# Order of work on ScalarE and VectorE in the experts' first steps and in the last expert's one-pair steps

### What does this kernel compute?

```python
x = attn_out                               # 2304 x 512
P = np.exp(x @ w_gate - (x @ w_gate).max())
for _ in range(8):                         # the normalisation
    P /= P.sum(1, keepdims=True) + 1e-09
    P /= P.sum(0, keepdims=True) + 1e-09
    P *= N / E
for e in range(E):                         # the expert steps
    h = np.maximum(x @ w1[e], 0.0)
    out += P[:, e:e + 1] * (h @ w2[e])
# then: rms norm, silu(xn @ w_gate) * (xn @ w_val) @ w_out
```

### What does the change do?

On ScalarE, step 0 takes its first snap ahead of the copies of the last attention pair. In steps 85 to 88 the fourth relu of the step before and the rounding of the last w1 operand come after the first snap of the step, and the late w2 chunk is rounded after the first relu; VectorE's list follows the same order. In the steps before these, the third add stands ahead of the evacuation of place 4. The eight rounds of the normalisation are spread over steps 5 to 10 by a table, two rounds in steps 7 and 10. In step 1 the first x low parts come before the second add.

```diff
--- before.py
+++ after.py
@@ -202,6 +202,15 @@
 TURN_PLACES = (1, 2, 4, 5)
 
 X_AT = [0, 1, 0]
+
+
+SINK_AT = [(5, 1), (6, 1), (7, 1), (7, 4), (8, 1), (9, 1), (10, 1), (10, 4)]
+assert len(SINK_AT) == SINK_STEPS
+
+
+def alone(s):
+
+    return CYCLE < s <= REST
 
 
 def build(nc, q_loc, k_loc, v_loc, q_str, k_str, v_str, gate_w, stream, rms_g, out):
@@ -867,18 +876,28 @@
                         w1_high(0, o)
             if 5 <= m < 7:
                 w2_high(m - 5)
-        for a in range(2):
-            x_out(MPAIRS - 1, a)
+        def late_w2(s):
+            for g in range(W2_CHUNKS):
+                if w2_step(g) == s and w2_late(g):
+                    w2_high(g)
 
         def moe_step(s):
             f = fetch_of(s)
             fetch = s == last_step(f) and f + 1 < FETCHES
             split = s == first_step(f) and f in SPLITS_LAST
-            for g in range(W2_CHUNKS):
-                if w2_step(g) == s and w2_late(g):
-                    w2_high(g)
+            if not alone(s):
+                late_w2(s)
             snap(s, 0)
+            if alone(s):
+                relu(s - 1, 3)
+                if first_step(f) == s:
+                    w1_high(f, 6)
+            if s == 0:
+                for a in range(2):
+                    x_out(MPAIRS - 1, a)
             relu(s, 0)
+            if alone(s):
+                late_w2(s)
             if s == 1:
                 for o in range(4):
                     x_high(2, o)
@@ -913,9 +932,10 @@
             if fetch:
                 w1_high(f + 1, 4)
                 w1_high(f + 1, 5)
-            relu(s, 3)
-            if fetch:
-                w1_high(f + 1, 6)
+            if not alone(s + 1):
+                relu(s, 3)
+                if fetch:
+                    w1_high(f + 1, 6)
             if split:
                 for n in range(4, NPROD):
                     half_high(f, n)
@@ -1159,8 +1179,8 @@
             if s == 4 and k == 3:
                 dve.wait_ge(plan_exp, 1)
                 sinkhorn_rows()
-            if s - 5 in range(SINK_STEPS // 2) and k in (1, 3):
-                i = 2 * (s - 5) + k // 3
+            if (s, k) in SINK_AT:
+                i = SINK_AT.index((s, k))
                 sinkhorn_cols(i)
                 if i < SINK_STEPS - 1:
                     sinkhorn_rows()
@@ -1174,31 +1194,49 @@
                 if s == SQUARES[p] + 2:
                     norm(p, 1)
 
-        def moe_step(s):
-            f = fetch_of(s)
-            fetch = s == last_step(f) and f + 1 < FETCHES
-            split = s == first_step(f) and f in SPLITS_LAST
+        def late_w2(s):
             for g in range(W2_CHUNKS):
                 if w2_step(g) == s and w2_late(g):
                     w2_low(g)
-            early_x(s)
-            add(s, 0)
-            low(s, 0)
-            evac(s, 0)
-            small_work(s, 0)
+
+        def early_w(s, f, fetch):
             if fetch:
                 w1_low(f + 1, 0)
                 w1_low(f + 1, 1)
             for g in range(W2_CHUNKS):
                 if w2_step(g) == s and not w2_late(g):
                     w2_low(g)
+
+        def moe_step(s):
+            f = fetch_of(s)
+            fetch = s == last_step(f) and f + 1 < FETCHES
+            split = s == first_step(f) and f in SPLITS_LAST
+            if not alone(s):
+                late_w2(s)
+            early_x(s)
+            if alone(s):
+                low(s - 1, 3)
+                if first_step(f) == s:
+                    w1_low(f, 6)
+            add(s, 0)
+            low(s, 0)
+            if alone(s):
+                late_w2(s)
+            evac(s, 0)
+            small_work(s, 0)
+            if s == 1:
+                x_low(2, 0)
+                x_low(2, 1)
+            if not alone(s):
+                early_w(s, f, fetch)
             evac(s, 1)
+            if alone(s):
+                early_w(s, f, fetch)
             small_work(s, 1)
             more_x(s, 0)
+            if s == 1:
+                x_low(2, 2)
             add(s, 1)
-            if s == 1:
-                for o in range(3):
-                    x_low(2, o)
             evac(s, 2)
             small_work(s, 2)
             low(s, 1)
@@ -1217,11 +1255,15 @@
             if fetch:
                 w1_low(f + 1, 4)
                 w1_low(f + 1, 5)
+            if alone(s + 1):
+                add(s, 2)
             evac(s, 4)
-            add(s, 2)
-            low(s, 3)
+            if not alone(s + 1):
+                add(s, 2)
+                low(s, 3)
+            small_work(s, 4)
             evac(s, 5)
-            if fetch:
+            if fetch and not alone(s + 1):
                 w1_low(f + 1, 6)
             if split:
                 for n in range(4, NPROD):
@@ -1498,8 +1540,8 @@
                 pe.wait_ge(row_max, 1)
                 nc.tensor.matmul(misc[1][:, 0:1], ones[0:1, :], top[0:1, 1:2], start=True, stop=True)\
                     .then_inc(max_all, 1)
-            if s - 5 in range(SINK_STEPS // 2) and k in (0, 3):
-                pe.wait_ge(part_ready, 2 * (s - 5) + k // 3 + 1)
+            if (s, k + 1) in SINK_AT:
+                pe.wait_ge(part_ready, SINK_AT.index((s, k + 1)) + 1)
                 nc.tensor.matmul(misc[1][:, 0:E], ones[:], col_part[:], start=True, stop=True).then_inc(cols_done, 1)
             for p in range(TP):
                 if s - SQUARES[p] in (1, 2) and k in TURN_PLACES:
```

### What does the profiler show before the change?

One profiled execution on the slowest core, in us unless ns is written; L12 is line 12 of the kernel. 1 busy time (PEld: TensorE's weight loads), 2 busy tenths in 40 slices (PEclk: granted clock), 3 DMA queues, 4 the chain that ended last, 5 costly groups with the idle time before them and its releaser, 6 DMA issues.

```text
span 2075.1 us, 29005 instructions
## 1 busy us (share of the span) xinstructions
PE 2056.7 (99%) x10873; PEld 1848.4 (89%) x10873; DVE 1339.2 (65%) x2478; ACT 754.2 (36%) x1714; POOL 246.6 (12%) x319
## 2 busy tenths in 40 slices
PE   9999999999999999999999999999999999999999
PEld 7889888998988998898898899899888899999998
DVE  6755766666656666666665666665666777676666
ACT  5642235333333333333333333323343444443332
POOL 1740011011000001101000001100112010010000
PEclk9999999999999999999999999999999999999999
DMA  6400111111111111111111111101110344555553
GB/s 209 140 1 21 44 44 44 44 49 46 52 58 58 44 44 44 44 48 44 54 51 64 44 44 44 44 21 36 57 46 26 115 169 175 191 198 196 197 200 112
DMA packets 107288, 164.00 MB, mean 79 GB/s; under 512 B 8624, under 2 KB 67728, under 8 KB 107152
## 3 DMA queue, kind: packets, MB, share of 16 engines
q1 hardware_dynamic: 107152, 162.15, 23.3%
HBM read 135.38 MB, written 26.74 MB: 78 GB/s over the span
## 4 chain that ended last, share of the span: by engine, by line
PE 95%; DVE 3%; ACT 1%; issue 1%; POOL 0%; DMA 0%; SPq 0%; DVEq 0%; ACTq 0%
PE ps L1399 30%; PE ps L1400 30%; PE ps L1398 30%; PE ps L1353 2%; PE ps L1324 1%; PE ps L1340 1%; DVE acc L1085 1%; PE ps L1315 0%; DVE acc L1081 0%; PE ps L1460 0%; PE ps L1363 0%; DVE wa_lo L1023 0%; PE ps L1482 0%; DVE h_lo L1101 0%; DVE x_lo L1012 0%
## 5 line engine op out<-in xcount | busy, mean ns | idle before, releaser
L1398 PE MATMUL ps<-x_hi,wa_hi 128*128 128x384 f32 x1596 | 538.6, 337 | 8.6 <-ACT h_sum L777 5.9
L1399 PE MATMUL ps<-x_lo,wa_hi 128*128 128x384 f32 x1596 | 537.2, 337 | 0.0
L1400 PE MATMUL ps<-x_hi,wa_lo 128*128 128x384 f32 x1596 | 535.8, 336 | 0.0
L1085 DVE SCALAR_TENSOR_TENSOR acc<-ps,plan,acc 128x512 f32<-128x512 f32 x504 | 375.8, 747 | 152.0 <-PE ps L1400 149.9
L1400 PE MATMUL ps<-w_hi,h_lo 128*128 128x512 f32 x1152 | 456.2, 396 | 0.0
L1399 PE MATMUL ps<-w_lo,h_hi 128*128 128x512 f32 x1152 | 454.4, 394 | 0.0
L1398 PE MATMUL ps<-w_hi,h_hi 128*128 128x512 f32 x1152 | 448.7, 390 | 2.3 <-DVE w_lo L1035 1.4
L1398 PEld LDWEIGHTS ps<-x_hi,wa_hi 128*128 128x128 f32 x1596 | 300.3, 188 | 33.2 <-ACT h_sum L777 8.4
L813 ACT ACTIVATE h_hi<-h_sum 128x384 fp32r<-128x384 f32 x288 | 151.3, 525 | 476.4 <-DVE h_sum L1095 476.4
L1399 PEld LDWEIGHTS ps<-x_lo,wa_hi 128*128 128x128 f32 x1596 | 300.3, 188 | 22.2
L1400 PEld LDWEIGHTS ps<-x_hi,wa_lo 128*128 128x128 f32 x1596 | 300.1, 188 | 0.0
(11 more groups left out here) (137 smaller groups left out, 2210.4 us busy)
## 6 DMA issues: line engine op xcount, KB each, us to landing
raw<-stream SPq DMA_DIRECT2D x180, 256.0 KB, 2.9
wb_hi<-kept_hi SPq DMA_DIRECT2D x18, 896.0 KB, 4.4
wb_lo<-kept_lo SPq DMA_DIRECT2D x18, 896.0 KB, 6.4
wa_hi<-kept_hi SPq DMA_DIRECT2D x17, 896.0 KB, 4.6
wa_lo<-kept_lo SPq DMA_DIRECT2D x17, 896.0 KB, 6.8
half_raw<-stream SPq DMA_DIRECT2D x48, 128.0 KB, 2.6
kept_hi<-half_hi SPq DMA_DIRECT2D x24, 256.0 KB, 2.4
kept_lo<-half_lo SPq DMA_DIRECT2D x24, 256.0 KB, 2.8
```

Of the source, the lines that this page charges most:

```text
L1085: ins = nc.vector.scalar_tensor_tensor(acc[:, tok, :], y, plan[:, tok, e:e + 1], acc[:, tok, :], ALU.mult, ALU.add)
L1398: nc.tensor.matmul(out_ap, a_hi, b_hi, start=first, stop=False, **free)
L1399: nc.tensor.matmul(out_ap, a_hi, b_lo, start=False, stop=False, **free)
L1400: return nc.tensor.matmul(out_ap, a_lo, b_hi, start=False, stop=last, **free)
```

### What were the times without the change?

| | |
|---|---|
| median of three runs | 2076.51 us |
| span of the profiled execution | 2075.1 us |
| PE busy | 2056.7 us (99%) |
| PE weight loads busy | 1848.4 us (89%) |
| DVE busy | 1339.2 us (65%) |
| ACT busy | 754.2 us (36%) |
| POOL busy | 246.6 us (12%) |
| chain that ended last | PE 95%, DVE 3%, ACT 1%, issue 1% |

### What happened to the run time?

Change in run time: -0.52%.

The changed kernel takes 2065.99 us (median of 5 runs, 2065.66 to 2066.33), the kernel before 2076.23 us (median of 5, 2073.70 to 2077.66). The ratio is 0.9948 with a 95% interval of [0.9935, 0.9961]: faster, by 10.2 us between the medians.

What follows compares the result with a forecast made beforehand. TensorE was taken to bound the kernel, so only its idle time could be won: 4.0 (snap) + 1.3 (step 0) + 2.5 (normalisation) - 0.5 (late w2) = 7.3 us, from 2076.5 to 2069.2 us, range 2065.5 to 2073.2 us.

Steps and rivals of the forecast that it cites:

- the sum: All places touched: 4.0 + 1.3 + 2.5 - 0.5 = 7.3 us less, from 2076.5 to 2069.2 us, 0.35%.
- its mechanism for the one-pair steps: Last expert's one-pair steps: snap queued on ScalarE behind late w2 rounding, fourth relu and w1 rounding; standing first, minus 4.0 us.
- The bound: 205 to 245 and 1470 to 1545 us: TensorE carries the span; only its idle time, about 2.9 and 4.4 us, can be won.
- Steps 0 and 1 were sized at 1.3 us: Step 0: the snap stood behind the last attention pair's copies; TensorE's one wait of 1.3 us goes.
- sized at 2.5 of 2.9 us: Steps 5 to 8: TensorE waits 2.0 us for h_lo, 0.9 us for w_lo; spread over six steps, about 2.5 us should go.
- the waits for the snap: Last expert's one-pair steps: TensorE waits four times for the snap, 4.0 us in all; all of it goes.
- the price: Late w2 chunk, split after the first relu: low part may come just after the fourth product, where first output wants it; 0.5 us.
- free work: Both stretches touched: work moved on engines other than TensorE costs nothing unless it makes TensorE wait anew.
- The forecast's way to the slow side: Late w2 misses by 1.5 us per one-pair step (6 us); steps 7, 10 overfill VectorE by 2 us each: 2081 us; slower 0.04.

### Why the forecast had the direction right and the gain too small

The main cause of the measured 10.2 us (2076.23 to 2065.99 us) is TensorE's idle time, with the slow start behind it, that the change removes at three places. By the start times of the steps in one trace of each kernel it is 2.4 us in steps 0 and 1, 3.6 us in steps 5 to 10 (the normalisation) and 3.0 us in steps 85 to 88, the last expert's one-pair steps, which need new weights in every step: 9.0 us. The last place keeps its gain only because VectorE no longer stands on late weights ahead of finished outputs: with that one order put back the kernel took 2082.56 us. Another 1.7 us of the traces are a shorter stretch at half clock.

The two traces differ by 10.6 us where 7.3 were forecast. The 3.3 us between them are 1.1 in steps 0 and 1, 1.1 in the normalisation and 1.7 from the clock, less 0.5 in the one-pair steps. So two things failed: the sum priced waits at their listed length, which made it too small, and its mechanism for the one-pair steps left out what VectorE's order does with late weights.

- **The bound was read rightly, but not only idle time can be won.** The forecast said that TensorE carries the span and that only its idle time can be won. TensorE's busy share rose from 37.08 to 39.87 of 40 us in 205 to 245 us and from 70.59 to 73.82 of 75 us in 1470 to 1545 us. But its busy time fell too, by 3.0 of the 10.6 us: 1.7 us is the clock, and most of the rest fits the slow starts behind the waits.
- **The step that failed in the sum: each wait was priced at its listed length.** A listed wait of 1.16 us costs 1.44 by the start times of the matmuls around it, since the first matmul starts later than the list says and the one behind it is late as well; the other waits there and in the normalisation's steps cost 0.24 to 0.28 us more than listed too.
- **Steps 0 and 1 were sized at 1.3 us; they gave 2.4 us.** With this part alone steps 0 and 1 took 11.71 and 19.23 us against 13.32 and 20.04 us. Step 0 gave 1.6 us for its listed wait of 1.3. For step 1 the forecast had no term, although VectorE's low part of h had made TensorE wait 0.6 us for the first product behind it; this wait is gone too.
- **The spread normalisation was sized at 2.5 of 2.9 us; it gave 3.6 us.** The waits listed in that stretch are gone, and with them the slow starts. Steps 9 and 10 pay 0.6 us back, which is in this sum. Alone, this part took 2076.02 us, no measurable gain on 2076.87 us: its 3.6 us stood in the trace, but the one-pair steps of the old order lost 4.6 us in that execution. With the new order of the one-pair steps in place, the other two parts together brought the time from 2072.98 to 2065.99 us.
- **In the one-pair steps the waits for the snap (ScalarE's copy of the running sum, 4.0 us) went, as forecast, but the price was 1.5 us and not 0.5.** The late w2 chunk, split after the first relu, makes the first output wait about 0.4 us in each of four steps, 0.65 us by the start times. By the traces the net is 3.0 us against 3.5 forecast. The forecast named ScalarE's queue as what held the snap; it was a chain over two engines. With only VectorE's third add moved ahead of two evacuations, three quarters of the snap's waits went (4.0 to 1.0 us).
- **The step that failed in the mechanism: the forecast took the rest of the one-pair steps for free work and left out what VectorE's order does with weights that land late.** In the kernel before, VectorE split the next weights ahead of the evacuation of two finished outputs. Where they land late, it stands still (3.3 us in step 85 of the trace of before, 3.7 us in that of the kernel with only the normalisation spread), the output banks stay full, and TensorE waits: 0.9 us in step 85 of the first, 1.9 and 1.8 us in steps 85 and 86 of the other. The forecast read 4.4 us of idle time in that stretch, summed only the 4.0 us of waits for the snap, and left this wait out, which the profile puts down to "issue" and not to an engine. The two waits also trade: with only the third add moved, the snap's waits fell by 3.0 us and those put down to issue rose from 0.9 to 1.9 us. The snap's earlier order makes it worse, since the next weights are asked for later in the step (5.8 us after its start against 4.1) and ScalarE waits for them 4.5 us against 3.0: with everything else of the change in place and only this split ahead of the evacuation, TensorE waited 10.4 us, its clock fell three times, and the kernel took 2082.56 us. Moving the split behind the evacuation turns a loss of 5.5 us against before into a gain of 10 (2082.56 against 2077.03 us by the medians, 3.5 us by the ratio; and 2065.99 against 2076.23 us).
- **The medians hold more than one pair of traces shows.** The kernel before takes 2074 to 2084 us, 6 of 29 and 9 of 23 runs above 2079. The kernels with the old one-pair steps, and that with only the add moved, spread by 7 to 10 us in 10 to 29 runs; the three that carry the whole new order there spread by 3.5, 2.7 and 0.7 us, and none of their 20 runs is over 2075. So part of this gain is the absence of bad executions. The three parts alone gained 3.2, 0.9 and 3.9 us by their medians, 8.0 us together and not 10.2. Why the weights land later in one execution than in another, no run shows.
- **1.7 us of the difference of the traces were not in the forecast, and nothing ties them to the change.** In the trace of before TensorE ran at 1.2 GHz for 6.8 us in steps 2 and 3, in that of after for 3.4 us. Of seven traces with the 18 small gate matmuls in one piece six have 6.8 us and one, that of the changed kernel, has 3.4; the trace with steps 0 and 1 changed alone and that of the whole change with only the split put back had 6.8. Whether the changed kernel would show 3.4 us again stays open; its five runs lie within 0.7 us.
- **The forecast's way to the slow side** was a w2 chunk 1.5 us late per step and two overfilled steps. The chunk was late by 0.4 us, and steps 7 and 10, which take two rounds of the normalisation, took 16.49 and 16.07 us; step 7 has one wait of 0.1 us, too short for the list. The real way to the slow side was the one above.

### What carries over to other kernels?

In an engine that works its list in order, never put work that waits for a transfer ahead of work that frees a buffer the bottleneck needs: in this kernel that cost nothing in a step where the transfer was early enough, and up to 3.6 us in a step where it was not. When a wait of the bottleneck ends on one engine, follow the chain back over the others before naming the list at fault, and size a gain by the start times of the steps rather than by the list of waits. And where the times of the old kernel spread over 8 us, look in more than one trace before giving a stretch its price.

### What did the runs show of the hardware?

- TensorE's granted clock fell from 2.4 to 1.2 GHz during 18 small matmuls in a row (16 rows, 8 columns; 4.2 to 6.0 us for all) in six of seven traces and 0.7 us behind them in the seventh, though the profile calls TensorE busy all the while. Cut in three groups of 1.5 us with full products between them, the same matmuls left the clock at 1.00 in the one trace of it, and steps 2 and 3 took 40.19 us against 41.16 and 42.7 to 42.9 us.
- Idle time does the same: at TensorE's waits of 3.4 to 3.6 us for an output bank the clock fell to 0.50 for 3.4 or 6.8 us, at two of the three before the wait was over, while the waits of 0.9 to 1.4 us of the kernel before had no such stretch at or right behind them. One of 1.8 us had 3.4 us at 0.50 behind it in one trace, one of 1.9 us in the same trace had none.
- The Trainium skill, page "TensorE: Matmul & The Clock Gate", section "HAM oscillation — how this bites in real kernels", describes a kernel whose waits for transfers drop TensorE's clock again and again; the trace with the split put back agrees, with three waits of 3.4 to 3.6 us and three stretches at half clock.
